# Second batch's output gate moved into the second channel loop, attention output normalised in place, ScalarE makes every u_hi

**Profiler page.** How to read it: one execution, slowest core, us unless ns; L and a number is a source line. 1 busy time by engine, 2 the same in 40 slices (tenths; PEclk the granted TensorE clock), 3 DMA queues, 4 the chain that set the end, 5 groups by cost and what they waited for, 6 DMA issues and landing times.

```text
span 279.6 us, 5217 instructions
## 1 busy us (share of the span) xinstructions
PE 259.5 (93%) x1974; PEld 241.3 (86%) x1974; DVE 171.4 (61%) x398; ACT 115.6 (41%) x214; POOL 81.5 (29%) x99
## 2 busy tenths in 40 slices
PE   0479899998999999999999999999999999999995
PEld 0469778677799999999999987899999999999884
DVE  7897978486867656635874204637663068653572
ACT  2644746487735353463413224321222332232531
POOL 4334588722956343461004000000040000040400
PEclk9959999999999999999999999999999999999998
DMA  6599998976683402100000010000000100000012
GB/s 214 162 279 332 298 258 216 311 239 185 182 246 98 143 3 81 58 19 2 0 0 2 24 49 0 0 0 2 0 2 0 70 2 1 0 2 0 25 47 73
DMA packets 26001, 25.37 MB, mean 91 GB/s; under 512 B 13944, under 2 KB 21720, under 8 KB 25976
## 3 DMA queue, kind: packets, MB, share of 16 engines
q1 hardware_dynamic: 21688, 18.39, 22.9%
q10 hardware_dynamic: 4288, 6.64, 7.2%
HBM read 23.01 MB, written 2.02 MB: 90 GB/s over the span
## 4 chain that ended last, share of the span: by engine, by line
PE 78%; ACT 5%; issue 5%; POOL 3%; DVE 2%; ACTq 0%; POOLq 0%; DVEq 0%
PE shared L1176 31%; PE h_ps L1326 23%; PE hv_ps L1195 3%; PE hv_ps L1199 3%; PE h_ps L1260 2%; PE s_ps L1260 2%; PE s_ps L1225 2%; PE shared L1287 2%; PE shared L1247 1%; POOL qs L602 1%; PE s_ps L1215 1%; PE shared L1340 1%; PE shared L1447 1%; PE shared L1237 1%; PE shared L1272 1%
## 5 line engine op out<-in xcount | busy, mean ns | idle before, releaser
L1109 DVE SCALAR_TENSOR_TENSOR h_lo<-shared,h_hi 128x384 fp32r<-128x384 f32 x48 | 26.6, 557 | 39.3 <-ACT h_hi L823 39.1
L1326 PE MATMUL h_ps<-ch_hi,h_hi 128*128 128x320 f32 x144 | 45.4, 315 | 0.0
L823 ACT ACTIVATE h_hi<-shared 128x384 fp32r<-128x384 f32 x48 | 23.3, 488 | 52.5 <-PE shared L1176 49.4
L1326 PE MATMUL h_ps<-ch_hi,h_lo 128*128 128x320 f32 x144 | 44.5, 309 | 0.0
L1326 PE MATMUL h_ps<-ch_lo,h_hi 128*128 128x320 f32 x144 | 44.3, 308 | 0.0
L1176 PE MATMUL shared<-u_hi,ch_hi 128*128 128x384 f32 x96 | 33.0, 344 | 1.1 <-DVE h_lo L1109 0.6
L1176 PE MATMUL shared<-u_lo,ch_hi 128*128 128x384 f32 x96 | 32.5, 339 | 0.0
L1176 PE MATMUL shared<-u_hi,ch_lo 128*128 128x384 f32 x96 | 32.4, 338 | 0.0
L1044 DVE SCALAR_TENSOR_TENSOR gate<-x,conv_sb,gate 128x384 f32<-128x384 f32 x44 | 27.5, 635 | 2.2 <-ACT gate L847 1.2
L1326 PEld LDWEIGHTS h_ps<-ch_hi,h_hi 128*128 128x128 f32 x144 | 27.1, 188 | 0.4 <-issue 0.2
L1326 PEld LDWEIGHTS h_ps<-ch_lo,h_hi 128*128 128x128 f32 x144 | 27.1, 188 | 0.0
(11 more groups left out here) (184 smaller groups left out, 542.0 us busy)
## 6 DMA issues: line engine op xcount, KB each, us to landing
G_all<-G_scratch SPq DMA_DIRECT2D x11, 512.0 KB, 5.6
o_sig<-on ACTq DMA_DIRECT2D x2, 960.0 KB, 6.3
k_in<-kT SPq DMA_DIRECT2D x24, 80.0 KB
q_in<-qT SPq DMA_DIRECT2D x24, 80.0 KB
v_in<-vn SPq DMA_DIRECT2D x12, 160.0 KB, 5.2
stage<-ch ACTq DMA_DIRECT2D x3, 640.0 KB, 5.8
out<-o_sb SPq DMA_DIRECT2D x12, 160.0 KB, 1.8
kn_in<-kn SPq DMA_DIRECT2D x10, 160.0 KB, 4.8
```

Of the source, the lines that this page charges most:

```text
L823: act.activation(h_hi[i % 3][:], ps_of(key)[:, 0:T], ACT.Relu).then_inc(hi_ready, 1)
L1109: took(dve.scalar_tensor_tensor(out=h_lo[i % 3][:], in0=ps_of(key)[:, 0:T], scalar=0.0, in1=h_hi[i % 3][:].bitcast(F32), op0=ALU.max, op1= ...
L1326: last = pe.matmul(h2_ps[t][:, 0:DM], a[:, tile_cols(t)], w[:, f, :], start=(f == 0 and n == 0), stop=(f == FT - 1 and n == 2))
```

**Timings so far.**

- median of 3 runs: 282.68 us (281.88 to 282.94)
- span of the profiled execution: 279.6 us
- busy: PE / DVE / ACT / POOL: 93% / 61% / 41% / 29%
- chain that ended last: PE / ACT / POOL / DVE: 78% / 5% / 3% / 2%
- TensorE busy, 0 to 55 us: 41.09 us
- TensorE busy, 55 to 65 us: 8.96 us
- TensorE busy, 65 to 72 us: 6.15 us
- TensorE busy, 80 to 125 us: 45.00 us

**Task.**

```python
for t in range(S):                      # B, H, S, D = 2, 8, 768, 40
    m_new = np.maximum(f_gate[:, :, t] + m, i_gate[:, :, t])
    ...
    C = f_stab * C + i_stab * np.einsum('bhd,bhe->bhde', vt, kt)
    n = f_stab * n + i_stab * kt
    denom = np.maximum(np.abs(nq), 1.0)
    y[:, :, t] = sigmoid(o_gate[:, :, t]) * (C @ qt) / denom
x = y as (B, S, H * D)                  # 2 x 768 x 320
u = x + (np.maximum(xt @ w_tok1, 0.0) @ w_tok2).transpose(0, 2, 1)
x = u + np.maximum(u @ w_ch1, 0.0) @ w_ch2            # 320 -> 1536 -> 320
gate = sigmoid(causal convolution of x with 5 taps per channel)
out = (gate * (x @ w_val)) @ w_out
```

**Patch.** The sigmoid over o_sig of batch 1 leaves the seam between token mixing and the first channel loop, and is made in three parts in steps 0, 1 and 4 of the second channel loop (q = 1). VectorE writes the normalised attention output straight into y instead of a tile yt; Pool gates it there in place: the copy of the last 64 columns first, then, behind a semaphore, the whole row. For batch 1 Pool does this behind the residual of q = 0. The casts of u_hi for the second half of batch 0, VectorE's before, are made by ScalarE, ahead of its load of the first ch2 piece (piece 4). The diagonal matrices are made in step 10 of q = 1 instead of at the end of q = 0.

```diff
--- before.py
+++ after.py
@@ -67,6 +67,8 @@
 SIG_AT = {5: 0, 7: 1, 9: 2}
 VAL_AT = {8: 0, 9: 1, 10: 2}
 OUT_AT = {11: (0,), 12: (1, 2)}
+DIAG_AT = 10
+GATE_AT = {0: 0, 1: 1, 4: 2}
 
 MASK_BANK = 2
 
@@ -191,7 +193,6 @@
         state = sb("state", [ROWS, HG * D1])
         apart = [sb(f"apart{k}", [P, 2, HG * D1]) for k in range(2)]
         kept = sb("kept", [ROWS, HG * D1])
-        yt = sb("yt", [P, DM])
         att_end = spot[0]
 
         place = [att_at]
@@ -289,6 +290,7 @@
         ht_ready = sem("ht_ready")
         y_ready = sem("y_ready")
         y_last = sem("y_last")
+        copy_gated = sem("copy_gated")
         ch2_done = sem("ch2_done")
         h2_full = sem("h2_full")
         h2_out = [sem(f"h2_out{t}") for t in range(TT)]
@@ -334,7 +336,7 @@
 
         HI = {}
         for key in jobs:
-            if key[0] == "ch1" or key[0] == "u" and key[1] != 1:
+            if key[0] in ("ch1", "u"):
                 HI[key] = len(HI) + 1
 
         def with_state(u):
@@ -581,6 +583,15 @@
                 pool.tensor_tensor(wv[:], v_in[u % 3][:], w_col[:, at:at + H].unsqueeze(2).broadcast_to([P, H, D1]),
                                    ALU.mult).then_inc(wv_ready, 1)
 
+            def gated(b, c):
+
+                done(pool, ("y", b * NC + c))
+                pool.wait_ge(o_ready, 1 + b * (c // 2 + 1))
+                og, to = o_sig[:, c, :], y[:, c, :]
+                pool.tensor_tensor(to[:, DM:DX], to[:, 2 * P:DM], og[:, 2 * P:DM], ALU.mult).then_inc(copy_gated, 1)
+                pool.wait_ge(copy_gated, (NC - 1) * b + c + 1)
+                pool.tensor_tensor(to[:, 0:DM], to[:, 0:DM], og, ALU.mult).then_inc(y_ready, 1)
+
             def attention(b, n):
                 u = b * NC + n
                 k = u % 2
@@ -602,16 +613,8 @@
                     pool.tensor_tensor(qs[k][:], q_in[k][:], decay[:], ALU.mult).then_inc(qs_ready, 1)
                 if (b, n) in LO_POOL_AT:
                     make_lo(pool, *LO_POOL_AT[b, n])
-                if n >= 1 and (b, n) != (0, NC):
-
-                    done(pool, ("y", u - 1))
-                    pool.wait_ge(o_ready, b + 1)
-                    if b > 0:
-                        full(pool, ("u", 1, 2))
-                    og, to = o_sig[:, n - 1, :], y[:, n - 1, :]
-                    pool.tensor_tensor(to[:, 0:DM], yt[:], og, ALU.mult)
-                    pool.tensor_tensor(to[:, DM:DX], yt[:, 2 * P:DM], og[:, 2 * P:DM],
-                                       ALU.mult).then_inc(y_ready, 1)
+                if b == 0 and 1 <= n < NC:
+                    gated(b, n - 1)
                 if n < NC - 2:
                     weigh(u + 1)
 
@@ -648,6 +651,9 @@
                     attention(1, ATT_AT[i])
             for q in range(NQ):
                 residual(q)
+                if q == 0:
+                    for c in range(NC):
+                        gated(1, c)
 
             q = NQ - 1
             full(pool, ("val", q - 1, 2))
@@ -669,9 +675,9 @@
                     last = act.activation(hi, raw, ACT.Copy)
                 last.then_inc(split_hi, 1)
 
-            def output_gate(b):
+            def output_gate(b, part=slice(0, NC)):
                 act.wait_ge(o_in, 16 * (b + 1))
-                act.activation(o_sig[:], o_sig[:], ACT.Sigmoid).then_inc(o_ready, 1)
+                act.activation(o_sig[:, part, :], o_sig[:, part, :], ACT.Sigmoid).then_inc(o_ready, 1)
 
             def columns(k):
 
@@ -725,7 +731,7 @@
             def x2_high(q, t):
                 done(act, ("x2", q, t))
                 if q == 0:
-                    y_waits(act, NU - 1)
+                    done(act, ("y", NU - 1))
                 else:
                     full(act, ("val", q - 1, 2))
                 act.activation(x2_hi[:, :, tile_cols(t)], x2[:, :, KW - 1 + t * P:KW - 1 + (t + 1) * P],
@@ -801,8 +807,11 @@
                         if q == 0 and d == 1:
                             exps(NC)
                     if q == 0:
+                        for d in range(3):
+                            key = ("u", 1, d)
+                            full(act, key)
+                            act.activation(u_hi[1][:, d, :], ps_of(key)[:, 0:T], ACT.Copy).then_inc(hi_ready, 1)
                         piece(act, 4)
-                        output_gate(1)
                         decays(NC + 1)
                         make_hi(4)
                         piece(act, 5)
@@ -823,6 +832,10 @@
                         act.activation(h_hi[i % 3][:], ps_of(key)[:, 0:T], ACT.Relu).then_inc(hi_ready, 1)
                     if q == 0 and i in ATT_AT:
                         attention(1, ATT_AT[i])
+                    if q == 1 and i in GATE_AT:
+                        output_gate(1, slice(2 * GATE_AT[i], 2 * GATE_AT[i] + 2))
+                    if (q, i) == (1, DIAG_AT):
+                        make_diag()
                     if q % 2 == 1 and i in TURN_AT:
                         for t in TURN_AT[i]:
                             x2_high(q - 1, t)
@@ -835,8 +848,6 @@
                             output(q - 1, t)
                 take_h2(q, 0)
                 take_h2(q, 2)
-                if q == 0:
-                    make_diag()
             q = NQ - 1
             output(q - 1, 0)
             for t in range(TT):
@@ -983,8 +994,9 @@
                                                           op0=ALU.mult, op1=ALU.max))
                     dve.wait_ge(vector_step, step)
                     settle(dve.reciprocal(rden[:], den[:]))
-                    if u >= 2:
-                        dve.wait_ge(y_ready, y_made(u - 2))
+                    to = y[:, n - 1, :]
+                    if b > 0:
+                        full(dve, ("u", 1, 2))
 
                     def by_group(t):
                         return t.rearrange("p (g j d) -> p j g d", g=2, d=D)
@@ -992,13 +1004,13 @@
                     heads = hv[:, :, 0:D].rearrange("p (j g) d -> p j g d", g=2)
                     last_of_0 = (b, n) == (0, NC)
                     ins = dve.tensor_tensor(
-                        heads if last_of_0 else by_group(yt[:]), heads,
+                        heads if last_of_0 else by_group(to[:, 0:DM]), heads,
                         rden[:].rearrange("p (j g) -> p j g", g=2).unsqueeze(3).broadcast_to([P, HG, 2, D]),
                         ALU.mult)
                     if last_of_0:
                         settle(ins)
                         dve.wait_ge(o_ready, 1)
-                        og, to = o_sig[:, n - 1, :], y[:, n - 1, :]
+                        og = o_sig[:, n - 1, :]
                         dve.tensor_tensor(by_group(to[:, 0:DM]), heads, by_group(og), ALU.mult)
                         cut = 2 * P - 6 * D
                         dve.tensor_tensor(to[:, DM:DM + D - cut], hv[:, 5, cut:D], og[:, 2 * P:7 * D], ALU.mult)
@@ -1088,12 +1100,7 @@
                     for k in (q, q + 1):
                         for d in range(3):
                             key = ("u", k, d)
-                            if k == 1:
-
-                                full(dve, key)
-                                settle(dve.tensor_copy(u_hi[1][:, d, :], ps_of(key)[:, 0:T]))
-                            else:
-                                dve.wait_ge(hi_ready, HI[key])
+                            dve.wait_ge(hi_ready, HI[key])
                             took(dve.tensor_tensor(u_lo[k % 2][:, d, :], ps_of(key)[:, 0:T],
                                                    u_hi[k % 2][:, d, :].bitcast(F32), ALU.subtract), key)
                             if q > 0 and k == q:
```

**After the run.** Change in run time: +1.4%.

The changed kernel takes 286.15 us (285.02 to 287.10) against 282.28 us (281.71 to 282.94) of the kernel before on the same chip: a ratio of 1.0135, with a 95% interval of 1.0109 to 1.0161. It is 3.9 us slower.

A forecast was written before the change was run, and what follows sets the result against it. TensorE, busy almost without a gap behind the seam, was taken not to win back time lost there. The late first ch2 load's +3.5 us, less about 0.3 for short landings, gave +3.2 us: 285.9 us, range 283.4 to 287.5.

The forecast's parts named there:

- The issue time: At the token-mixing seam, the first ch2 load waits behind three copies, until near 64.9 us instead of 60.04.
- Landing, rounding, h_hi: At the seam, rounding starts near 70.1, h_hi near 71.4 us; TensorE's second ch1 group moves by about 3.5 us.
- The second load: In the first channel loop, the next ch2 load is issued behind the rounding copy and is late by as much.
- The gates at "about nothing": Output gates moved out of the seam, like diag and Pool's products, cost TensorE about nothing.
- The gain of 0.56 us from ScalarE's copies: At the seam, TensorE's 0.56 us wait for VectorE's cast and subtraction of u (1,0) goes with ScalarE's copy.
- The total: Whole kernel: +3.2 us, 285.9 us, range 283.4 to 287.5; slower 0.78, within 0.5% 0.14, faster by over 0.5% 0.08.
- less 0.3: In the sum at the seam, about 0.3 us taken off the +3.5 us since some landings are the short ones.

**Why the prediction was right, and where its parts were off.**

**The main cause.** The change put three ScalarE copies, each waiting for TensorE, ahead of the issue of a DMA load in ScalarE's program. The load of the first ch2 piece left at 65.50 instead of 60.04 us, ScalarE waited 2.72 us for it with the rectified h_hi queued behind, and TensorE waited 3.77 instead of 0.39 us. With the load moved ahead of the copies and everything else of the change kept, the kernel took 282.86 us, 1.0017 times (0.9994 to 1.0040) the kernel before, against 1.0135 times (1.0109 to 1.0161) for the change as made: 1.18%, or 3.3 us, of the 3.9 us are the late load. With the load late in the kernel before and nothing else changed, that kernel took 1.0180 times (1.0138 to 1.0222) its former time.

**The issue time.** The prediction put the issue near 64.9 us, behind the wait of the third copy. It was 65.50 us in a trace whose token mixing began 0.55 us later than before (the first a_hi, the rounded hidden values of the token mixing, at 55.53 against 54.98 us; 54.50 to 55.53 us in the profiles of the kernels that have the changed code up to there, so this is a matter of the single execution), so 64.95 us with that taken off. The reading behind it held in every run: the load left in the instant in which the last waiting copy ahead of it was released (65.50 and 65.50 us; 63.45 and 63.45 us with two copies ahead). The Trainium skill, "TensorE: Matmul & The Clock Gate", section "Architectural detail: the array is 16× 32×32, not 1× 128×128", calls ScalarE's and VectorE's queues strict FIFO. The traces agree for the copies. A DMA issue is held by the waits ahead of it and not by the work: in the kernel before the load left at 60.04 us, and the copy ahead of it in the program, already released but behind other work, ran at 60.43.

**Landing, rounding, h_hi.** Forecast: landed near 70.1, h_hi near 71.4, TensorE about 3.5 us later than 68.95. Measured: 70.00, 71.18 and 72.30 us, so 3.35 us later. The path is the one that was forecast, and it carried the sum. That the figures agree so closely is luck: the trace came 0.55 us late to this point, and the landing took 4.5 us where the prediction used the median of 5.2. With the 0.55 us taken off, this step cost 2.8 us and not 3.5. The row for this moment was there: the load that the kernel before issued at 65.91 us was in use 4.2 us later.

**The second load.** The prediction let it be late by as much, at no further cost. The second rounding copy started at 75.28 us, 5.1 us later than before (70.16), since the load was in use 5.3 instead of 4.2 us after its issue. What that costs is read where the clock stayed at 1.00: from the second ch1 group to the first h_ps product it took 6.78 us before, 7.43 us with the load behind two copies of three, and 7.17 us in the changed kernel with matmuls run in its wait. So it is 0.4 to 0.65 us that the prediction left out. In the profile of the changed kernel the same stretch took 8.69 us without any wait of TensorE, and there the rest is the lower clock.

**The gates at "about nothing".** The prediction put the moved output gates at about nothing. Missed. In step 0 of q = 1 (the second channel loop), a table load (1.28 us) and the first gate part (0.74 us) stood between two h_hi, and TensorE waited 0.74 us at the next transpose, where the kernel before waited 0.26 us, one group earlier. From the first h_ps product to this transpose it took 51.85 us (80.99 to 132.84) against 51.42 (75.73 to 127.15), so 0.4 us more. With the gates in steps 4, 6 and 8 the wait was gone, and the kernel (load first too) took 281.65 us, 0.9987 times before (0.9965 to 1.0009). The Trainium skill, "ScalarE: Activation LUTs", section "What ACT_TABLE_LOAD costs", gives about 1283 ns for the load itself, and 1283 ns is what every load took here. The same section adds a drain of about 1380 ns to a switch. The trace differs: in the kernel before a copy ended at 60.92, the load began at 60.94 and the sigmoid at 62.23 us, so a switch took 1.3 us here and no drain shows on either side of the load.

**The gain of 0.56 us from ScalarE's copies.** The prediction let TensorE's wait of 0.56 us for VectorE's cast go. It went, but that didn't shorten the kernel. With the load first, TensorE waited 0.93 us for the first h_lo, 0.54 us more than before: ScalarE has to come through the copy of u (1,2) and the decays to h_hi, and that chain set the time, not VectorE's cast. The sigmoid and the two table loads that left the seam (4.37 us) had filled time in which ScalarE otherwise waits for TensorE's u.

**The total.** Forecast 285.9 us, measured 286.15 us. The loss was 3.9 us against 3.2 forecast; part of the closeness is that the kernel before measured 282.28 us here and 282.68 in the runs that the forecast started from. The errors also cancel: the first load cost 2.8 us instead of 3.5 less 0.3, and the second load (0.4 to 0.65 us) and the gates (0.4 us) weren't in the sum. Together these are 3.6 to 3.85 us at full clock, an estimate from the stretches of the traces above. The mechanism was foreseen, the size in part by luck.

**What to carry to other kernels.**

A waiting instruction holds back every DMA issue behind it in its engine's program, so before work that waits is moved onto an engine, look at which loads that engine issues behind it, and put those issues first. Price a landing by the row of a load issued at the same moment, and ask what the next load in the chain then holds up. When a profile shows slack on an engine, ask which of its instructions merely fill a wait: taking them away gives nothing back. A table switch belongs where the next consumer of that engine has a few microseconds of slack, not at the head of a loop.

**What the runs showed of the hardware.**

TensorE's clock fell to 1.2 GHz (granted clock 0.50 from 72.3 to 77.6 us) after the engine had stood idle for 3.77 us, and also after an idle of 3.54 us in the kernel with only the load late. After an idle of 1.80 us (the load behind two copies) it stayed at 1.00, and so it did with matmuls run in the place of the wait. The Trainium skill, "TensorE: Matmul & The Clock Gate", section "Part 1: The HAM clock gate (the "warmup" mystery)", has the same two levels and lets an idle array fall to the lower; the traces agree. The 16 ch1 matmuls started 0.32 us apart instead of 0.17, 2.4 us in all, but only 1.0 to 1.5 us of that showed behind them: with the clock kept up, TensorE had waits in the same stretch, 0.47 us for a copy of VectorE and 0.34 us right behind an h_lo.

Loads of 640 KB from ScalarE's queue landed between 4.1 and 6.8 us after their issue, and most of that goes with the moment of the issue, over all eight profiles: 5.5 to 5.8 us for those issued near 60 us, 4.1 to 4.5 us for those issued from 63.4 to 66.2 us, 4.8 to 6.4 us from 67.5 to 70.1 us, and 6.3 to 6.8 us from 72.8 to 76.5 us. The load issued at 70.01 us in the changed kernel took 5.2 us and the one issued at 69.77 us in the kernel with only the load late 6.4, so 1.2 us stay uncertain even at the same moment, which is more than the change had to give.
